# Loading r once instead of twice with zeros, and the experts' first weights behind the fourth chunk

**Profiler page.** One profiled execution on the slowest core, in us unless ns is written; L12 is line 12 of the kernel. 1 busy time (PEld: TensorE's weight loads), 2 busy tenths in 40 slices (PEclk: granted clock), 3 DMA queues, 4 the chain that ended last, 5 costly groups with the idle time before them and its releaser, 6 DMA issues.

```text
span 1360.4 us, 25745 instructions
## 1 busy us (share of the span) xinstructions
PE 1345.6 (99%) x9552; PEld 1129.3 (83%) x9552; DVE 742.9 (55%) x1103; ACT 606.3 (45%) x1137; POOL 393.8 (29%) x303
## 2 busy tenths in 40 slices
PE   8999999999999999999999999999999999999998
PEld 6999978888888888888888888888888888888886
DVE  7888845534333333333434333344676777776776
ACT  7899942212112112112112112122677777777775
POOL 8899851101101001011011011011354344344332
PEclk9999999999999999999999999999999999999999
DMA  8788621101101101101101101011000000000011
GB/s 291 244 262 271 190 89 40 39 16 39 40 22 39 39 15 39 39 15 39 39 15 39 41 21 53 24 39 39 0 23 23 0 24 23 0 23 0 24 47 71
DMA packets 36426, 79.41 MB, mean 58 GB/s; under 512 B 4000, under 2 KB 4128, under 8 KB 36384
## 3 DMA queue, kind: packets, MB, share of 16 engines
q1 hardware_dynamic: 36240, 78.88, 18.1%
q10 hardware_dynamic: 144, 0.00, 0.0%
HBM read 69.38 MB, written 4.77 MB: 55 GB/s over the span
## 4 chain that ended last, share of the span: by engine, by line
PE 96%; POOL 1%; DVE 1%; issue 1%; ACT 0%; DVEq 0%; POOLq 0%
PE ps L1103 43%; PE ps L1116 43%; PE ps L1004 3%; PE ps L1043 3%; PE ps L1080 2%; PE ps L1072 2%; POOL r_sc L405 1%; PE ps L1032 1%; PE ps L1093 0%; DVE h_ang L916 0%; POOL x_lo L410 0%; DVE acc L973 0%; PE ps L984 0%; DVE h_ang L921 0%; DVE acc L938 0%
## 5 line engine op out<-in xcount | busy, mean ns | idle before, releaser
L1116 PE MATMUL ps<-h_hi,w_split 128*128 128x512 f32 x1728 | 578.7, 389 | 1.5 <-DVE h_lo L926 1.5
L1103 PE MATMUL ps<-x_hi,w_split 128*128 (+1 forms) x1728 | 578.5, 389 | 1.0 <-issue 1.0
L600 ACT ACTIVATE h_hi<-ps 128x512 fp32r<-128x512 f32 x192 | 114.9, 598 | 621.8 <-PE ps L1103 621.8
L842 DVE SCALAR_TENSOR_TENSOR h_lo<-ps,h_hi 128x512 fp32r<-128x512 f32 x192 | 132.8, 691 | 463.2 <-ACT h_hi L600 463.2
L1116 PEld LDWEIGHTS ps<-h_hi,w_split 128*128 128x128 f32 x1728 | 324.4, 188 | 69.7 <-DVE h_lo L926 2.4
L1103 PEld LDWEIGHTS ps<-x_hi,w_split 128*128 128x128 f32 x1728 | 324.4, 188 | 68.7 <-issue 1.4
L1116 PE MATMUL ps<-h_lo,w_split 128*128 128x512 f32 x864 | 336.1, 389 | 0.0
L1103 PE MATMUL ps<-x_lo,w_split 128*128 (+1 forms) x864 | 336.1, 389 | 0.0
L431 POOL TENSOR_TENSOR w_split<-w_raw,w_split 128x512 f32 (+1 forms) x72 | 105.0, 1460 | 683.1 <-ACT w_split L572 683.1
L468 POOL TENSOR_TENSOR h_lo<-h_ang,h_hi 128x512 fp32r<-128x512 f32 x94 | 121.9, 1297 | 248.1 <-ACT h_hi L653 248.1
L1103 PEld LDWEIGHTS ps<-x_lo,w_split 128*128 128x128 f32 x864 | 162.2, 188 | 33.5
(11 more groups left out here) (81 smaller groups left out, 980.2 us busy)
## 6 DMA issues: line engine op xcount, KB each, us to landing
rk<-rk_groups SPq DMA_DIRECT2D x23, 1280.0 KB, 6.5
p_bc<-p_rows SPq DMA_DIRECT2D x48, 256.0 KB, 3.2
w_raw<-w_up SPq DMA_DIRECT2D x12, 768.0 KB, 5.0
w_raw<-w_dn SPq DMA_DIRECT2D x12, 768.0 KB, 5.4
vv<-v_groups SPq DMA_DIRECT2D x24, 256.0 KB, 3.4
out<-acc SPq DMA_DIRECT2D x5, 768.0 KB, 3.9
x_lo<-y_sb SPq DMA_DIRECT2D x36, 96.0 KB, 2.7
rk<-rk_groups SPq DMA_DIRECT2D x1, 768.0 KB, 4.8
```

Source lines behind the costliest of these rows:

```text
L600: nc.scalar.activation(h_hi[k % HB][:, :], ps[:, k % 2, :], ACT.Relu).then_inc(relu_hi, 1)
L842: nc.vector.scalar_tensor_tensor(h_lo[k % HB][:, :], ps[:, k % 2, :], 0.0, h_hi[k % HB][:, :].bitcast(F32), ALU.max, ALU.subtract).then_in ...
L1103: last = nc.tensor.matmul(ps[:, k % 2, :], up(parity, w, i, k % FT), x[:, i, ds(col, TB)], start=i == 0 and n == 0, stop=i == KT - 1 and n ...
L1116: last = nc.tensor.matmul(ps_acc[half][:, m, :], down(parity, w, ft, m), h[k % HB][:, :], start=ft == 0 and n == 0, stop=ft == FT - 1 and ...
```

**Old kernel.**

- time, median of 3 runs: 1361.44 us
- profiled execution: time, span: 1362.17 us, 1360.4 us
- TensorE busy: 1345.6 us (99%)
- VectorE, ScalarE, GpSimd busy: 742.9, 606.3, 393.8 us
- granted TensorE clock, mean: 1.00 of full
- data moved: 79.41 MB
- loads of rk, 1280 KB each: 23, median 6.5 us to landing
- first group's two transfers of rk: 768 KB and 512 KB
- loads of v, 256 KB each: 24, median 3.4 us to landing
- each load of an expert's weights: 768 KB

**Reference program.**

```python
for t in range(S):                     # B, H, S, D = 4, 8, 768, 48
    cur = einsum('bhd,bhe->bhde', u * k[:, :, t], v[:, :, t])
    y[:, :, t] = einsum('bhd,bhde->bhe', r[:, :, t], state + cur)
    state = w * state + einsum('bhd,bhe->bhde', k[:, :, t], v[:, :, t])
x = y as (3072 tokens, 384)
p = domain_probs / (domain_probs.sum(-1) + 1e-9)
x = sum over 4 experts of p[:, e] * (relu(x @ w1[e]) @ w2[e])     # 384 -> 1024 -> 384
h = x @ w_in                                                     # 384 -> 2048
return (h * cos(h)) @ w_out                                      # 2048 -> 384
```

**Change tried.** rk now holds k by time, r by time, k by channel, and then the two blocks by head. Of these the host sends only the first three. The blocks by head are filled from the same rows of r with two small transfers of 64 partitions each, next to the transfer of the three planes; the zeros are written once for each of the four buffers: those of rk 0 by GpSimd and VectorE, of rk 1 by GpSimd, of rk 2 by VectorE, of rk 3 by ScalarE, the last two inside the first group. The views and r_sc, r_late have the head outside the batch. The quads' products use 112 partitions instead of 128, and only three of four planes of k_mix are cleared. The load of the experts' first weights is issued behind the fourth chunk.

```diff
-        K_T, R_T, K_N = 0, 3, 4
-        BLOCKS = slice(1, 3)
-        FRONT = slice(0, 3)
-        BACK = slice(3, 5)
+        K_T, R_T, K_N = 0, 1, 2
+        FIRST_HEAD, SECOND_HEAD = 3, 4
+        BLOCKS = slice(3, 5)
+        LOADS = 3
...
+            def load_heads(c, q, landed):
+                for rows, head in ((slice(0, HP), FIRST_HEAD), (slice(HP, 128), SECOND_HEAD)):
+                    sp.dma_start(rk[q][rows, head, :], rk_groups[4 * c + q, R_T, rows, :]).then_inc(landed, 16)
...
-                sp.dma_start(rk[q][:, :, :], rk_groups[4 * c + q, :, :, :].rearrange("z p f -> p z f")
+                load_heads(c, q, rk_in[q])
+                sp.dma_start(rk[q][:, 0:3, :], rk_groups[4 * c + q, :, :, :].rearrange("z p f -> p z f")
                              ).then_inc(rk_in[q], 16)
...
-            sp.dma_start(rk[0][:, FRONT, :], first[:, FRONT, :]).then_inc(front_in, 16)
-            sp.dma_start(rk[0][:, BACK, :], first[:, BACK, :]).then_inc(rk_in[0], 16)
+            load_heads(0, 0, front_in)
+            sp.dma_start(rk[0][:, K_T, :], rk_groups[0, K_T, :, :]).then_inc(front_in, 16)
+            sp.sem_inc(rk_in[0], 16)
+            for z in (R_T, K_N):
+                sp.dma_start(rk[0][:, z, :], rk_groups[0, z, :, :]).then_inc(rk_in[0], 16)
...
+            with sp.Fori(0, NC - 2) as c:
+                attention_block(c, False)
             sp.dma_start(w_raw[:, :], w_up[0, :, :]).then_inc(w_in, 16)
-            with sp.Fori(0, NC - 1) as c:
-                attention_block(c, False)
+            attention_block(NC - 2, False)
...
-            nc.gpsimd.memset(k_mix[:, :, :], 0.0).then_inc(cleared, 1)
+            nc.gpsimd.memset(rk[0][0:HP, SECOND_HEAD, :], 0.0).then_inc(cleared, 1)
+            pool.wait_ge(cleared, 1)
+            nc.gpsimd.memset(k_mix[:, 0:QUAD - 1, :], 0.0).then_inc(cleared, 1)
...
+            nc.gpsimd.memset(rk[1][0:HP, SECOND_HEAD, :], 0.0).then_inc(heads_clear, 1)
+            pool.wait_ge(heads_clear, 1)
+            nc.gpsimd.memset(rk[1][HP:128, FIRST_HEAD, :], 0.0).then_inc(heads_clear, 1)
+            pool.wait_ge(heads_clear, 2)
             pool.wait_ge(tables, 1)
+            pool.wait_ge(cleared_dve, 2)
...
+                if clear:
+
+                    for head, rows in ((FIRST_HEAD, slice(HP, 128)), (SECOND_HEAD, slice(0, HP))):
+                        nc.scalar.activation(rk[3][rows, head, :], half_pi[rows, 0:1].broadcast_to([HP, TB]),
+                                             ACT.Copy, scale=0.0).then_inc(heads_clear_a, 1)
...
             nc.vector.memset(a_sb[1][:, 0:B, :], 0.0).then_inc(cleared_dve, 1)
+            nc.vector.memset(rk[0][HP:128, FIRST_HEAD, :], 0.0).then_inc(cleared_dve, 1)
...
+                if clear:
+
+                    nc.vector.memset(rk[2][0:HP, SECOND_HEAD, :], 0.0).then_inc(heads_clear_dve, 1)
+                    nc.vector.memset(rk[2][HP:128, FIRST_HEAD, :], 0.0).then_inc(heads_clear_dve, 1)
...
-                            last = nc.tensor.matmul(scores[rows, a, :, :, s], k_mix[:, s, at_col:at_col + HC],
-                                                    r[:, a, :, m, s], start=True, stop=True)
+                            last = nc.tensor.matmul(scores[rows, a, :, :, s], k_mix[0:PR, s, at_col:at_col + HC],
+                                                    r[0:PR, :, a, m, s], start=True, stop=True)
```

More of the change, by code:

```diff
@@ L123, in build @@
         rings = at[0]
-        r_sc = [sb(f"r_sc{i}", [128, B, 2, C // 2]) for i in range(RING)]
+        r_sc = [sb(f"r_sc{i}", [128, 2, B, C // 2]) for i in range(RING)]
         k_sc = [sb(f"k_sc{i}", [128, B, C]) for i in range(RING)]
@@ L145, in build @@
         state = sb("state", [128, Q, B, D])
-        r_late = sb("r_late", [128, B, 2, C // 2])
+        r_late = sb("r_late", [128, 2, B, C // 2])
         k_sc += [sb(f"k_sc{i}", [128, B, C]) for i in range(RING, 2 * NL)]
@@ L204, in build @@
         cleared_dve = sem("cleared_dve")
+        heads_clear = sem("heads_clear")
+        heads_clear_a = sem("heads_clear_a")
+        heads_clear_dve = sem("heads_clear_dve")
         wu_in = sem("wu_in")
@@ L262, in by_head @@
         def by_head(q):
-            return rk[q][:, BLOCKS, :].rearrange("p z f -> p (z f)").rearrange("p (a h c) -> p a h c", a=B, h=2)
+            return rk[q][:, BLOCKS, :].rearrange("p h (a c) -> p h a c", a=B)
         def unused(t, b):
@@ L333, in load_down @@
                 sp.dma_start(w_raw[:, :], w_dn[u, :, :]).then_inc(w_in, 16)
-            first = rk_groups[0, :, :, :].rearrange("z p f -> p z f")
-            sp.dma_start(rk[0][:, FRONT, :], first[:, FRONT, :]).then_inc(front_in, 16)
-            sp.dma_start(rk[0][:, BACK, :], first[:, BACK, :]).then_inc(rk_in[0], 16)
+            load_heads(0, 0, front_in)
[3 more added lines that the diff above has]
+                sp.dma_start(rk[0][:, z, :], rk_groups[0, z, :, :]).then_inc(rk_in[0], 16)
             sp.dma_start(ident_sb[:, :], ident).then_inc(consts_in, 16)
@@ L389, in _ @@
             pool.sem_inc(gated_lo, TILES * UNITS1)
+            pool.wait_ge(cleared, 3 + NL)
+            nc.gpsimd.memset(rk[1][0:HP, SECOND_HEAD, :], 0.0).then_inc(heads_clear, 1)
+            pool.wait_ge(heads_clear, 1)
+            nc.gpsimd.memset(rk[1][HP:128, FIRST_HEAD, :], 0.0).then_inc(heads_clear, 1)
+            pool.wait_ge(heads_clear, 2)
             pool.wait_ge(tables, 1)
+            pool.wait_ge(cleared_dve, 2)
             def scale_r(c, q):
@@ L394, in scale_r @@
                 if isinstance(c, int) and c == 0 and q == 0:
-                    pool.wait_ge(front_in, 16)
+                    pool.wait_ge(front_in, 16 * LOADS)
                 else:
-                    pool.wait_ge(rk_in[q], 16 * (c + 1))
+                    pool.wait_ge(rk_in[q], 16 * LOADS * (c + 1))
+                if q == 2:
+                    pool.wait_ge(heads_clear_dve, 2)
+                if q == 3:
+                    pool.wait_ge(heads_clear_a, 2)
                 for lev, b in enumerate(LEVELS[:POOL_LEVELS]):
@@ L401, in scale_r @@
                     pool.wait_ge(level_done, used(c, q, lev, POOL_LEVELS))
-                    src = by_head(q).rearrange("p a h (n t i) -> p (a h n) t i", t=2, i=b)[:, :, 1, :]
-                    dst = r_sc[n % RING][:, :, :, :].rearrange("p a h (n i) -> p (a h n) i", i=b)
+                    src = by_head(q).rearrange("p h a (n t i) -> p (h a n) t i", t=2, i=b)[:, :, 1, :]
+                    dst = r_sc[n % RING][:, :, :, :].rearrange("p h a (n i) -> p (h a n) i", i=b)
                     pw = pw_up[:, q, 0:b].unsqueeze(1).broadcast_to([128, TB // b, b])
@@ L516, in late_r @@
                 if isinstance(c, int) and c == 0 and q == 0:
-                    act.wait_ge(front_in, 16)
+                    act.wait_ge(front_in, 16 * LOADS)
                 else:
-                    act.wait_ge(rk_in[q], 16 * (c + 1))
+                    act.wait_ge(rk_in[q], 16 * LOADS * (c + 1))
+                if q == 1:
+                    act.wait_ge(heads_clear, 2)
+                if q == 2:
+                    act.wait_ge(heads_clear_dve, 2)
+                if q == 3:
+                    act.wait_ge(heads_clear_a, 2)
                 act.wait_ge(level_done, START + NL * (4 * c + q))
                 b = LEVELS[POOL_LEVELS]
-                src = by_head(q).rearrange("p a h (n t i) -> p (a h n) t i", t=2, i=b)[:, :, 1, :]
-                dst = r_late[:, :, :, :].rearrange("p a h (n i) -> p (a h n) i", i=b)
+                src = by_head(q).rearrange("p h a (n t i) -> p (h a n) t i", t=2, i=b)[:, :, 1, :]
+                dst = r_late[:, :, :, :].rearrange("p h a (n i) -> p (h a n) i", i=b)
                 for p in range(b):
@@ L527, in late_r, with front @@
                                          scale=pw_up[:, q, p:p + 1] if p else 1.0).then_inc(r_late_done, 1)
-            def front(c, q, more=True, between=None):
+            def front(c, q, more=True, between=None, clear=False):
                 c, q = c + q // Q, q % Q
@@ L575, in _ @@
             act.wait_ge(wu_in, 16)
+            act.wait_ge(cleared, 1)
+            act.wait_ge(cleared_dve, 2)
             late_r(0, 0)
@@ L578, in _ @@
             nc.scalar.activation(pw_dn[:, :, :], pw_up[:, :, ::-1], ACT.Copy).then_inc(turned, 1)
-            front(0, 0)
+            front(0, 0, clear=True)
             act.wait_ge(nat_t, 1)
@@ L736, in expert_weights @@
                                         ALU.mult).then_inc(p_done, 1)
-            dve.wait_ge(cleared_dve, 1 + NL)
-            dve.wait_ge(cleared, 2 + NL)
+            dve.wait_ge(cleared_dve, 2 + NL)
+            dve.wait_ge(cleared, 3 + NL)
             def wait_rk(c, q):
                 if isinstance(c, int) and c == 0 and q == 0:
-                    dve.wait_ge(front_in, 16)
+                    dve.wait_ge(front_in, 16 * LOADS)
                 else:
-                    dve.wait_ge(rk_in[q], 16 * (c + 1))
```

(17 more changed lines are left out.)

**Outcome.** Run time stayed within half a per cent, up by 0.24%.

The changed kernel takes 1365.34 us (median of 18 executions, 1361.36 to 1368.62) against 1361.46 us of the kernel before (18 executions in the same rounds). The ratio is 1.0024, 95% interval 1.0016 to 1.0031: slower by about a quarter of a per cent, where 1359.0 us was forecast. The profiled execution took 1368.62 us, its span is 1366.8 us.

A forecast was written before the change was run, and what follows sets the result against it. TensorE was taken to bound 48 to 148 us, and halts resembling late instructions behind queued loads the first four groups. 1361.4 - 2.7 + 0.5 - 0.4 = 1358.8, called 1359.0 us as halts may go only in part; range 1356.8 to 1361.8.

The forecast's parts named there:

- bytes saved in the steady stretch: Attention stage, 48 to 148 us: TensorE is busy throughout and loads land ahead of use, so saved bytes are worth nothing.
- GpSimd's wait of 2.70 us for TensorE: First four groups: with the halts gone, the next r_sc follows its predecessor directly, letting about 2.7 us through.
- 4.5 us less of full queue: Before the first chunk's end: about 1.8 MB of 6.6 MB queued goes, some 4.5 us at 395 GB/s.
- the second scaling's wait of 0.40 us for its load: Second r_sc on GpSimd: its 0.40 us load wait goes, entered as -0.4 us in the sum.
- the halts without a releaser: TensorE stands still 1.40 us at 17.30 and 1.68 us at 23.65; both should mostly go, minus 3.1 us at most.
- the clear on VectorE: Before the powers: costs up to 0.48 us and starts GpSimd's first r_sc that much later, +0.5 us in the sum.
- The strongest way to the other side: Halts unrelated to data traffic stay and only the 0.48 us clear shows: 1361.9 us; no chance of its own given.

**Why the prediction was wrong.**

The main cause of the measured outcome is the fall of TensorE's clock to half, in 14 of 18 executions, whose mean clocks of 0.995 to 0.997 make it some 8 to 14 us in all (2 x 0.003 x 1364 to 2 x 0.005 x 1368). In the profiled one it was 0.50 from 20 to 30 us and half for some 3.4 us more from 50 us on, and 6.4 us of span were lost, all before 155 us. What makes these falls frequent is the way in which the change loads the first four groups, in three transfers each and five for the first. With the first chunk loaded in single transfers again, zeros included, and all else of the change kept but the clears of those buffers, the kernel took 1361.83 us, a ratio of 0.9999 to the kernel before (0.9987 to 1.0012), and the clock stayed full in 8 of 12 executions; with the change it did in 4 of 18, before it in 55 of 71. The clears put back beside the single transfers gave 1362.32 us, ratio 1.0005 (0.9994 to 1.0016), with a full clock in 7 of 12. Taken together that is 15 of 24 with single first transfers and 12 of 50 in the four kernels with split ones, so, as far as these counts reach, it is the transfers. Short falls of some 3.4 us remained with the single ones.

A smaller part is not the clock: without a fall the changed kernel took 1362.85 us (four executions) against 1361.5 us, so the gain that was forecast was missing there too. That some of it can be had is suggested by the fastest executions with single first transfers, 1359.43 and 1359.69 us, below the fastest of the 71 of the kernel before, 1360.55 us.

Point by point:

- **That bytes saved in the steady stretch, where TensorE is always busy, are worth nothing**: right as far as seen. With three-part loads in the later chunks, and single ones in the first, the time was that of the kernel before (ratio 0.9999).
- **That GpSimd's wait of 2.70 us for TensorE, before its fourth scaling of r, goes once the halts go, the -2.7 us of the sum and its only large term**: wrong, and this decided the forecast. The halts did not go, TensorE ran at half clock from 20 to 30 us, and the wait became 4.64 us; the scaling started at 29.41 us instead of 26.07.
- **That 1.8 MB fewer mean 4.5 us less of full queue, worked out at 395 GB/s**: wrong, and the step behind the one above. The rate was taken as given and depended on what was in the queue. In the changed kernel it was 327 GB/s from 10 to 15 us and 256 from 15 to 20 us, where the kernel before moved 394 and 397, with the engines at 1.06 and 0.92 of their time instead of 1.05 both times. (Part of the second figure is the weights that are no longer queued: with only these moved away it was 295 GB/s at 0.92.) From 5 to 10 us, where three issues a group take longer to send off, it was 258 instead of 371.
- **That the second scaling's wait of 0.40 us for its load goes**: wrong, it became 1.77 us. Three transfers leave between 4.69 and 6.43 us instead of one at 3.23 us, and move more slowly.
- **That the halts without a releaser, in which TensorE stands still and the profile shows nothing that it waits for, come from the weights and the zeros in the queue and mostly go, worth up to 3.1 us**: wrong. With only the weights moved away the halts near 17 and 23 us were 1.12 and 1.95 us (1.40 and 1.68 before), in the changed kernel 1.21, 0.96, 0.70 and 1.12 us in the first 50 us. One execution with the first chunk in single transfers had no halt between 18.7 and 40.6 us, so they do move with the loads; by what rule was not found.
- **That the clear on VectorE costs up to 0.48 us at the start**: too much. GpSimd's first scaling started 0.10 us later (5.88 us instead of 5.78).
- **What was not weighed**: that TensorE's clock could fall. The sum has no term for the clock. The window read for this stretch showed a clock of 1.00, while it also showed TensorE idle for 1.81 us of the 8.80 us from 11.2 to 20 us. The strongest way to the other side was put at 1361.9 us, by the clear alone; the fall of the clock was on no list, and it was worth more than every term of the sum: 6.4 us in the profiled execution.

How the transfers bring the clock down is shown in part. That late work on GpSimd is enough is shown: with its second scaling of r, and so all that follows it there, held back in the kernel before, from 11.17 to 12.73 us, and nothing else changed, the clock stayed full in 3 of 10 executions instead of 24 of 31, and the time was 1364.6 us, ratio 1.0018 (1.0006 to 1.0031). That it is needed is not: with the second group's load sent ahead, GpSimd did not wait at all, yet a halt grew to 2.22 us, TensorE idled 2.63 us from 15 to 20 us, and the kernel took 1365.8 us with a full clock in 1 of 10. Nor is it shown that idle in that stretch decides it: filled with products of zeros, from 2.30 down to 1.23 us, it left falls in 7 of 12 executions, and in the kernel with GpSimd held back TensorE idled 2.07 us from 30 to 35 us in an execution whose clock stayed at 1.00. Which property of the transfers matters, their number, their 64 partitions or their rate, was not tried.

The Trainium skill, page "TensorE: Matmul & The Clock Gate", section "HAM oscillation — how this bites in real kernels", describes waits for loads between groups of matmuls that let the clock fall to half. The trace agrees with the fall, to 0.50; that the clock follows idle in a simple way the runs here do not show.

**What to carry to other kernels.**

Work out a saving in a full queue from a rate only where the transfers keep their number and shape; splitting one load into three may cost more than the bytes it saves, above all at the start, where the three took 1.74 us to send off instead of 0.44 us. Before a change to the first microseconds, look at how much TensorE idles there: if it stands still for a good part of a stretch, the clock may be a term of the sum: here a delay of 1.6 us on GpSimd alone moved the median by 2.9 us (1364.6 against 1361.66 us). Where the clock falls in some executions only, compare the mean clock of each execution, not only the medians, and remember that a mean of 0.999 can hide a short fall.

**What the runs showed of the hardware.**

- The clock falls in some executions of a program and not in others, for a reason that was not found: the kernel before kept it full in 55 of 71. In the rounds in which this was 24 of 31, the medians with and without a fall were 1361.5 and 1365.1 us.
- What the halts without a releaser wait for stays open. A load of instructions moves shortly ahead of them: in the changed kernel the queue of instructions moved one packet between 17 and 18 us, and the halt began at 18.49 us. The same holds for all 13 halts of TensorE of 0.7 us or more in the chains of four traces between 12 and 50 us (before, changed, second group's load first, first chunk in single transfers): a packet moved within the 3 us ahead. But about half of the packets have no such halt behind them. The view of the DMA queues of that one microsecond (queue, kind: packets, MB, share of 16 engines):

```profile
q1 hardware_dynamic: 135, 0.27, 96.6%
q8 instruction: 1, 0.02, 8.0%
```

  8.0% of 16 engines for 1 us is 1.28 us of engine time for that packet, while the loads held the engines at 96.6%. That the halts are waits for instructions is a guess from this neighbourhood, not shown. The Trainium skill, page "Runtime: NRT & Kernel Launch", section "Instruction fetch mechanics", says that instructions come in blocks of 16 KiB over a DMA queue of the sequencer's own, and that this is mostly hidden; the size agrees with the 0.02 MB, and whether it was hidden no run here shows.
- Split first loads moved fewer bytes in the same busy time of the transfer engines: 308 to 332 GB/s from 10 to 15 us in the four kernels with split first loads, 387 to 394 in the five with single ones, at 1.04 to 1.08 of the engines' time in all nine. The Trainium skill, page "DMA: Bandwidth & Descriptors", section "Rules for kernel authors", advises one transfer of 128 partitions over two to disjoint halves, because both halves share the same engines. The runs fit that advice, but do not tell the halves from the larger number of transfers.
